# Event-ordered programs for ScalarE, VectorE and GpSimd, a third buffer of mixed inputs, and block means copied from PSUM into the value tiles

### What is the reference?

```python
def _attn_ref(q, k, v) -> np.ndarray:
    B, H, S, D = q.shape
    block, window = (32, 16)
    nb = S // block
    scale = 1.0 / np.sqrt(D)
    k_sum = k.reshape(B, H, nb, block, D).max(axis=3)
    v_sum = v.reshape(B, H, nb, block, D).mean(axis=3)
    scores_l = scale * np.matmul(q, k.transpose(0, 1, 3, 2))
    pos = np.arange(S)
    mask_l = np.abs(pos[:, None] - pos[None, :]) < window
    scores_s = scale * np.einsum('bhsd,bhnd->bhsn', q, k_sum)
    scores_s = scores_s + np.log(block)
    scores_l_m = np.where(mask_l, scores_l, -1000000000.0)
    scores_all = np.concatenate([scores_l_m, scores_s], axis=-1)
    scores_all = scores_all - np.max(scores_all, axis=-1, keepdims=True)
    a = np.exp(scores_all)
    a = a / (np.sum(a, axis=-1, keepdims=True) + 1e-09)
    v_all = np.concatenate([v, v_sum], axis=2)
    return np.matmul(a, v_all).astype(np.float32)

def _moe_ref(x, mu_k, mu_r, w_k, w_v, w_r) -> np.ndarray:
    B, S, D = x.shape
    x_prev = np.concatenate([np.zeros((B, 1, D), dtype=np.float32), x[:, :-1, :]], axis=1)
    xk = mu_k * x + (1.0 - mu_k) * x_prev
    xr = mu_r * x + (1.0 - mu_r) * x_prev
    k = np.maximum(xk @ w_k, 0.0)
    v = k * k @ w_v
    r = 1.0 / (1.0 + np.exp(-(xr @ w_r)))
    return (r * v).astype(np.float32)

def _moe2_ref(x, w_tok1, w_tok2, w_ch1, w_ch2) -> np.ndarray:
    xt = x.transpose(0, 2, 1)
    h = np.maximum(xt @ w_tok1, 0.0) @ w_tok2
    u = x + h.transpose(0, 2, 1)
    h2 = np.maximum(u @ w_ch1, 0.0) @ w_ch2
    return (u + h2).astype(np.float32)

def reference(...):
    attn_out = _attn_ref(**attn_kwargs)
    x = np.ascontiguousarray(attn_out.transpose(0, 2, 1, 3)).reshape(B, S, H * D)
    x = _moe_ref(x=x, **moe_kwargs)
    return _moe2_ref(x=x, **moe2_kwargs)
```

### Which lines change?

`mixt` gets a third buffer. The first four groups' means are copied by ScalarE from PSUM straight into `VW`, where the other groups' means still go by DMA; the queue's order of loads changes with that. `exps`, `keep`, `sums`, `turned_out`, `norm`, `windows` and the mixes of the next tile take other places in the lists of ScalarE, VectorE and GpSimd; the last two or three mixes of a tile move into the next tile's lists. The first two gates wait for six mixes of the next tile, not eight. The window mask is built in a key window tile. TensorE's list is the same but for twelve more warm-up matmuls and the semaphores that `attend` waits for.

```diff
--- before.py
+++ after.py
@@ -90,7 +90,7 @@
         warm = sb("warm", [P, 1])
         hid = sb("hid", [P, 3, 2, TT], F32R)
         sig = sb("sig", [P, ST, DM])
-        mixt = sb("mixt", [P, 2, TT])
+        mixt = sb("mixt", [P, 3, TT])
         relu = sb("relu", [P, 2, TT])

         att = ExitStack()
@@ -105,7 +105,7 @@
         nm = sb("nm", [P, 2, 2 * SL], scope=att)
         rs = sb("rs", [P, 2, 2 * SL], scope=att)
         ri = sb("ri", [P, 2, 2 * SL], scope=att)
-        wmask = sb("wmask", [P, WIN], scope=att)
+        wmask = KW[0][:, 0, 0:WIN]
         mb = sb("mb", [P, HALVES, SL, KC], BF16, scope=att)
         lp = sb("lp", [P, SL, NSUM], BF16, scope=att)
         sel = sb("sel", [P, GU, BLK], scope=att)
@@ -148,7 +148,7 @@
         summed, inverted, normed = sem("summed"), sem("inverted"), sem("normed")
         p_turned, pt_out0, pt_out1 = sem("p_turned"), sem("pt_out0"), sem("pt_out1")
         attended, o_kept = sem("attended"), sem("o_kept")
-        vsummed, vm_made = sem("vsummed"), sem("vm_made")
+        vsummed, vm_made, vw_means = sem("vsummed"), sem("vm_made"), sem("vw_means")
         xr_scaled, xr_made = sem("xr_scaled"), sem("xr_made")
         mix_scaled, mix_made, mix_hi, mix_lo = sem("mix_scaled"), sem("mix_made"), sem("mix_hi"), sem("mix_lo")
         r_done, r_gated = sem("r_done"), sem("r_gated")
@@ -257,6 +257,14 @@
                 eng.wait_ge(scored, n - 2)
             eng.dma_start(QT[n % 3][:, :], qT[CB * b + p, :, TT * half:TT * half + TT]).then_inc(q_in[n % 3], 16)

+        def load_means(eng, n):
+
+            b, half, p = bh(n)
+            eng.wait_ge(attended, n - 2)
+            eng.wait_ge(vm_made, p + 1 if b == 0 else CB + 1)
+            mean = Vm[b][BLK * p:BLK * p + NSUM, :].unsqueeze(1).broadcast_to([NSUM, GU, P])
+            eng.dma_start(VW[n % 3][WIN:KC, :, :], mean).then_inc(vm_in[n % 3], 16)
+
         @block.sync
         def _(sp):
             def load_v(n):
@@ -264,14 +272,6 @@
                 if n >= 3:
                     sp.wait_ge(attended, n - 2)
                 sp.dma_start(VW[n % 3][0:WIN, :, :], vwin[b, half, p]).then_inc(v_in[n % 3], 16)
-
-            def load_means(n):
-                b, half, p = bh(n)
-                if n >= 3:
-                    sp.wait_ge(attended, n - 2)
-                sp.wait_ge(vm_made, p + 1 if b == 0 else CB + 1)
-                mean = Vm[b][BLK * p:BLK * p + NSUM, :].unsqueeze(1).broadcast_to([NSUM, GU, P])
-                sp.dma_start(VW[n % 3][WIN:KC, :, :], mean).then_inc(vm_in[n % 3], 16)

             def load_vnat(b, p):
                 if b > 0:
@@ -290,36 +290,32 @@
             load_q(sp, 2)
             load_vnat(0, 1)
             load_v(1)
-            load_means(0)
-            load_group(4)
             load_k(sp, 3)
             load_q(sp, 3)
             load_vnat(0, 2)
             load_v(2)
-            load_means(1)
+            load_group(4)
+            load_vnat(0, 3)
+            load_v(3)
             load_k(sp, 4)
             load_q(sp, 4)
-            load_vnat(0, 3)
-            load_means(2)
-            load_v(3)
             load_group(0)
-            load_means(3)
             load_v(4)
-            load_means(4)
+            load_means(sp, 4)
             load_k(sp, 5)
             load_q(sp, 5)
             load_group(1)
+            load_group(2)
             for p in range(CB):
                 load_vnat(1, p)
-            load_group(2)
+            load_v(5)
+            load_means(sp, 5)
             load_group(3)
-            load_v(5)
-            load_means(5)
             for n in range(PRE + 1, NG):
                 load_k(sp, n)
                 load_q(sp, n)
                 load_v(n)
-                load_means(n)
+                load_means(sp, n)
             for i, (slot, col, free) in enumerate(loads):
                 if free is not None:
                     sp.wait_ge(*free)
@@ -345,7 +341,7 @@
             const(pool.memset(ident[:, :], 0.0))
             const(pool.affine_select(out=ident[:, :], in_=ident[:, :], compare_op=ALU.not_equal, fill=1.0, base=0,
                                      pattern=[[-1, P]], channel_multiplier=1))
-            const(pool.memset(wmask[:, :], 0.0))
+            const(pool.memset(wmask, 0.0))
             for g in range(2):
                 part = wmask[QU * g:QU * g + QU, :]

@@ -397,7 +393,7 @@
             def mix_low(t, which, c):
                 m = mix_index(t, which, c)
                 pool.wait_ge(mix_hi, m + 1)
-                pool.tensor_tensor(xkr[:, which, 1, c, :], mixt[:, m % 2, :],
+                pool.tensor_tensor(xkr[:, which, 1, c, :], mixt[:, m % 3, :],
                                    xkr[:, which, 0, c, :].bitcast(F32), ALU.subtract).then_inc(mix_lo, 1)

             def mix_next(t, i):
@@ -420,47 +416,46 @@
             group_low(0, 3)
             for t in range(TILES):
                 a0, a1, a2, a3 = (group_of(t, a) for a in range(4))
+                if a0 is not None:
+                    norm(a0)
                 if t == 0:
                     group_low(1, 0)
                     group_low(1, 1)
-                if a0 is not None:
-                    norm(a0)
                 if a1 is not None:
                     windows(a1)
+                mix_next(t + 1, 0)
                 if t == 0:
                     for c in range(LG):
                         group_low(2, c)
-                    group_low(1, 2)
-                    group_low(1, 3)
-                mix_next(t + 1, 0)
                 if a1 is not None:
                     norm(a1)
                 if a2 is not None:
                     windows(a2)
                 mix_next(t + 1, 1)
                 if t == 0:
+                    group_low(1, 2)
+                    group_low(1, 3)
                     group_low(3, 0)
                     group_low(3, 1)
-                    group_low(3, 2)
-                mix_next(t + 1, 2)
                 if a2 is not None:
                     norm(a2)
-                if t == 0:
-                    group_low(3, 3)
                 if a3 is not None:
                     windows(a3)
-                mix_next(t + 1, 3)
+                if t == 0:
+                    group_low(3, 2)
+                    group_low(3, 3)
+                mix_next(t + 1, 2)
                 if t == 0:
                     for c in range(LG):
                         group_low(4, c)
-                mix_next(t + 1, 4)
-                mix_next(t + 1, 5)
                 if a3 is not None:
                     norm(a3)
-                mix_next(t + 1, 6)
-                mix_next(t + 1, 7)
+                mix_next(t + 1, 3)
+                mix_next(t + 1, 4)
                 if t + 1 < TILES and group_of(t + 1, 0) is not None:
                     windows(group_of(t + 1, 0))
+                for i in range(5, 2 * DC):
+                    mix_next(t + 1, i)
             for i in range(len(loads)):
                 late_low(i)

@@ -498,12 +493,20 @@
                 act.wait_ge(attended, n + 1)
                 act.activation(X[:, CB * b + p, at:at + TT], bank[av_bank(n)][:, 0:TT], ACT.Copy).then_inc(o_kept, 1)

-            def means(b, p=None):
-
-                act.wait_ge(vsummed, p + 1 if b == 0 else CB + 1)
-                rows = slice(BLK * p, BLK * p + BLK) if b == 0 else slice(0, P)
-                act.activation(Vm[b][rows, :], bank[6 if b == 0 else 5][rows, 0:P], ACT.Copy,
-                               scale=1.0 / BLK).then_inc(vm_made, 1)
+            def first_means(p):
+
+                act.wait_ge(vsummed, p + 1)
+                if p >= 3:
+                    act.wait_ge(attended, p - 2)
+                part = bank[6][BLK * p:BLK * p + NSUM, 0:P]
+                act.activation(VW[p % 3][WIN:KC, :, :], part.unsqueeze(1).broadcast_to([NSUM, GU, P]), ACT.Copy,
+                               scale=1.0 / BLK).then_inc(vw_means, 1)
+                rows = slice(BLK * p, BLK * p + BLK)
+                act.activation(Vm[0][rows, :], bank[6][rows, 0:P], ACT.Copy, scale=1.0 / BLK).then_inc(vm_made, 1)
+
+            def means():
+                act.wait_ge(vsummed, CB + 1)
+                act.activation(Vm[1][:, :], bank[5][:, 0:P], ACT.Copy, scale=1.0 / BLK).then_inc(vm_made, 1)

             def first_xr(c):
                 act.wait_ge(mu_in, 16)
@@ -515,9 +518,9 @@
                 b, half = t // 2, t % 2
                 at = 1 + TT * half
                 act.wait_ge(o_kept, 4 * t + c + 1)
-                if m >= 2:
-                    act.wait_ge(mix_lo, m - 1)
-                act.activation(mixt[:, m % 2, :], X[:, CB * b + c, at:at + TT], ACT.Copy,
+                if m >= 3:
+                    act.wait_ge(mix_lo, m - 2)
+                act.activation(mixt[:, m % 3, :], X[:, CB * b + c, at:at + TT], ACT.Copy,
                                scale=mu[:, DC * which + c:DC * which + c + 1]).then_inc(mix_scaled, 1)

             def mix_high(t, which, c):
@@ -525,7 +528,7 @@
```

(163 more changed lines are left out.)

### What did one profiled run look like?

How to read it: one execution, slowest core, us unless ns; L and a number is a source line. 1 busy time by engine, 2 the same in 40 slices (tenths; PEclk the granted TensorE clock), 3 DMA queues, 4 the chain that set the end, 5 groups by cost and what they waited for, 6 DMA issues and landing times.

```text
span 568.1 us, 7723 instructions
## 1 busy us (share of the span) xinstructions
PE 505.4 (89%) x3112; PEld 428.3 (75%) x3112; DVE 207.0 (36%) x363; ACT 150.2 (26%) x347; POOL 142.8 (25%) x146
## 2 busy tenths in 40 slices
PE   8877987669976879777899979999999999999997
PEld 6644766457865758665798868888989998889995
DVE  5326563353433243522554357331222122213112
ACT  2434443142333333432332202311111111111110
POOL 2217873473032131302623337211000000000000
PEclk9887999778988989888999979999999999999999
DMA  6649722021201100000223222010100010001001
GB/s 226 233 145 356 174 70 70 0 70 41 66 6 56 56 1 27 1 1 34 97 85 86 77 69 57 0 57 0 57 0 1 1 55 1 0 1 55 1 1 55
DMA packets 23522, 33.92 MB, mean 60 GB/s; under 512 B 1984, under 2 KB 13504, under 8 KB 23488
## 3 DMA queue, kind: packets, MB, share of 16 engines
q1 hardware_dynamic: 23056, 33.04, 18.8%
q10 hardware_dynamic: 432, 0.40, 0.2%
HBM read 29.10 MB, written 3.15 MB: 57 GB/s over the span
## 4 chain that ended last, share of the span: by engine, by line
PE 76%; POOL 7%; issue 6%; DVE 6%; ACT 5%; ACTq 0%; POOLq 0%; DVEq 0%
PE bank L1038 22%; PE bank L1040 21%; PE bank L1039 21%; POOL Pr L380 3%; PE bank L1112 2%; PE bank L1077 2%; POOL xkr L400 2%; PE bank L1098 2%; PE bank L1136 1%; PE bank L1124 1%; ACT Pr L483 1%; DVE mx L772 1%; POOL Wa L390 1%; PE bank L1231 1%; PE bank L1084 1%
## 5 line engine op out<-in xcount | busy, mean ns | idle before, releaser
L1038 PE MATMUL bank<-xkr,Wa 128*128 128x384 f32 x320 | 110.3, 345 | 0.0
L1040 PE MATMUL bank<-xkr,Wa 128*128 128x384 f32 x320 | 107.7, 337 | 0.0
L1039 PE MATMUL bank<-xkr,Wa 128*128 128x384 f32 x320 | 107.5, 336 | 0.0
L1038 PE MATMUL bank<-Wa,hid 128*128 128x512 f32 x192 | 83.3, 434 | 0.0
L1040 PE MATMUL bank<-Wa,hid 128*128 128x512 f32 x192 | 81.0, 422 | 0.0
L1039 PE MATMUL bank<-Wa,hid 128*128 128x512 f32 x192 | 80.6, 420 | 0.0
L726 ACT ACTIVATE hid<-bank 128x384 fp32r<-128x384 f32 x48 | 23.6, 492 | 165.6 <-PE bank L1040 165.6
L1024 DVE SCALAR_TENSOR_TENSOR hid<-bank,hid 128x384 fp32r<-128x384 f32 x48 | 26.8, 558 | 110.9 <-ACT hid L726 110.7
L1038 PEld LDWEIGHTS bank<-xkr,Wa 128*128 128x128 f32 x320 | 60.4, 189 | 2.8 <-issue 0.6
L1039 PEld LDWEIGHTS bank<-xkr,Wa 128*128 128x128 f32 x320 | 60.5, 189 | 2.5 <-issue 0.2
L1040 PEld LDWEIGHTS bank<-xkr,Wa 128*128 128x128 f32 x320 | 60.2, 188 | 0.0
(11 more groups left out here) (105 smaller groups left out, 699.4 us busy)
## 6 DMA issues: line engine op xcount, KB each, us to landing
RawA<-in_w SPq DMA_DIRECT2D x5, 1024.0 KB, 7.7
RawA<-in_w SPq DMA_DIRECT2D x20, 256.0 KB, 2.7
VW<-in_vwin SPq DMA_DIRECT2D x16, 288.0 KB, 3.8
KT<-in_k SPq DMA_DIRECT2D x8, 400.0 KB, 4.3
Vnat<-in_vnat SPq DMA_DIRECT2D x8, 384.0 KB, 7.2
out_x<-X SPq DMA_DIRECT2D x12, 256.0 KB, 2.9
QT<-in_q SPq DMA_DIRECT2D x14, 192.0 KB, 3.9
RawT<-in_w SPq DMA_DIRECT2D x10, 256.0 KB, 3.8
```

The source lines that it names most:

```text
L1038: pe.matmul(dst, left[0], right[0], start=start, stop=False)
L1039: pe.matmul(dst, left[0], right[1], start=False, stop=False)
L1040: return pe.matmul(dst, left[1], right[0], start=False, stop=stop)
```

### How long did it take before?

| | us |
|---|---|
| median of 3 runs | 568.69 (567.66 to 572.9) |
| profiled execution, its own time | 569.77 |
| span of its trace | 568.1 |
| TensorE matmul busy | 505.4 (89%) |
| VectorE busy | 207.0 (36%) |
| ScalarE busy | 150.2 (26%) |
| GpSimd busy | 142.8 (25%) |

### What happened to the run time?

The edit saved 10.4% of the run time.

The kernel after takes 510.43 us (median of 4 runs, 508.17 to 512.3) against 568.21 us before: ratio 0.8965, 95% interval 0.8904 to 0.9026, 58 us less. The forecast was 546 us, 530 to 560.

What follows compares the result with a forecast made beforehand. TensorE was taken as the bound, with idle time and lost clock between 75 and 285 us to recover. Half of 28.4, plus 8, 2 and 4, less 5, made net 23 us: 546 us, range 530 to 560.

Steps and rivals of the forecast that it cites:

- The pauses and their reason: Between 75 and 285 us TensorE waits because in-order engines do something else first, such as a relu waiting for a product.
- Half of the 28.4 us: Transposes on TensorE waiting for GpSimd's normalised probabilities, 28.4 us: half saved, as scores to normalised stays a several-microsecond chain.
- 4 us by the clock: Between 75 and 285 us, TensorE gains 4 us from a higher granted clock as pauses shrink.
- some 17 us of lost clock: Between 75 and 285 us, about 17 us lost at a granted clock of 0.90, which falls after pauses.
- 5 us: Cost: first relu product may wait for a tile's last two mixes, some 2 us in each of two or three tiles.
- Copies (8 us): Products on TensorE waiting for VectorE's copy of the transposed probabilities, 12.6 us: 8 us saved.
- windows with gates (2 us): TensorE's waits for key windows (4.4 us) and the gate (2.7 us): 2 us saved together.
- Loads and means move little: In the first 75 us, the changed loads and means move little.
- the stretch from 350 us on: TensorE is busy 213.84 of 218 us at full clock; nothing in the change reaches it, so it stays.
- the 42 us that it read as idle: Between 75 and 285 us TensorE is busy 167.82 of 210 us, so 42 us idle.

### Why was the prediction right in direction and too small?

The main cause of the 58 us: the new places of the attention steps and of the next tile's mixes, taken together, emptied TensorE's program of its pauses between the fifth group and the last, and the clock stayed full. In that stretch the same 1248 matmuls took 154.6 us instead of 211.5; 37.9 us were idle time (40.5 to 2.6) and 19.1 us busy time at the higher clock (0.90 to 1.00). With all lists new and the old start the kernel took 512.29 us, within the noise of the 510.43 of the whole change; with the new start alone 568.44, as before.

- **The pauses and their reason: right.** The forecast named the waits for normalised probabilities (28.4 us) and for the copies of the transposed ones (12.6 us), and put them down to exponentials and copies standing behind steps that wait for a product. With the attention steps and GpSimd's list alone moved (543.63 us) these waits fell from 42 to 7.2 us; with the mixes alone moved (564.37 us) they stayed at 29.4 and 12.6 us.
- **"Half of the 28.4 us" (14 us): mis-sized.** It was halved because the chain from scores to normalised was thought too long for its slot. But the wait fell to 4.1 us. Inside the stretch it was 24.7 us, and all of that went; only what lies ahead of the tiles is left. The chain was long (19.5 us for the third group of the second tile) because its steps waited in lists; with nothing ahead of them it took 6.6 us and ended 3.2 us before TensorE needed it.
- **"4 us by the clock": the term that was furthest off.** The forecast itself read some 17 us of lost clock from the stretch and then returned a quarter of it. With 2.6 us of idle time left the clock was 1.00 over the stretch, and 19.1 us came back. That the clock is a cost of its own was shown by filling the old pauses with matmuls of zeros: no list moved, as much time was left between the kernel's own matmuls (42.3 us against 40.5), and yet the clock rose to 0.98 and the stretch became 13.8 us shorter. The Trainium skill, "TensorE: Matmul & The Clock Gate", section "HAM oscillation — how this bites in real kernels", describes a kernel whose waits for DMA throttle TensorE again each time, so that each burst of matmuls starts cold. The traces agree, with waits for other engines in place of DMA: 0.90 with the pauses, 1.00 without.
- **"5 us" against it, a relu product waiting for the two mixes moved into the next tile: did not happen.** No such wait is among those of the kernel after. The danger lay on the other side: with those mixes left at the end of the tile, and attention ahead of them, TensorE waited 14.5 us for the gates, the steps at a tile's end that wait for the mixes. Moving them is what pays for moving the attention, and the forecast booked it as a cost.
- **Copies (8 us) and windows with gates (2 us):** in the stretch the waits for VectorE's copies fell by all of their 10.4 us, those for windows by 3.1 and for gates by 0.8 us. Both were forecast on the low side.
- **"Loads and means move little": right.** The new start alone has a ratio of 0.9989 (0.9948 to 1.0031). And the stretch from 350 us on stayed as forecast: from the last group's keep to the end it is 300.8 us before and 300.3 after.
- **The third buffer** was not priced. With two buffers in the new lists the kernel took 513.97 us, an interval that overlaps the one of three. The Trainium skill, "Perfetto Trace Analysis", section "Optimization Strategy", says that a gap repeating through a stretch can mean too little SBUF or PSUM for the next tile, the buffer count being one reason. Here pauses repeated in each tile, and the runs show their reason to be the order of the lists.

Together: 23 us were forecast from 14 + 8 + 2 + 4 - 5. By the traces the stretch gave 24.7 + 10.4 + 3.1 + 0.8 us of waits, less 1.2 us of a new one (a product that waits for VectorE's low part of the squared relu in the first tile), and 19.1 us by the clock: 56.9 us. The forecast took the waits of the whole span for those of the stretch, which adds up to more than the 42 us that it read as idle; the slip is small beside the two terms above.

### What carries over to other kernels?

When a reordering removes all pauses of a stretch, price it by the stretch itself: its idle time, plus its busy time times the share of the clock that is missing (171.0 x 0.10 = 17 us here; 19.1 were measured). Where each engine runs one fixed list, moving one kind of work forward can move the wait to what falls behind it, as it did here to the mixes ahead of the gates (14.5 us); look for who then comes last, and move both. A half of such a change that measures little alone (3 us) can still be what gives the other half its worth (24 to 56 us).

### What did the hardware show that was not expected?

Matmuls of zeros between the kernel's own held the granted clock at 0.98 where it had been 0.90. Some 24 us of added TensorE time, placed where TensorE would have waited, made a kernel 2.2% faster (ratio 0.9728 to 0.9835), with no other engine's list changed but for writing the zeros once. How few of them would do was not tried.
